# Local scores of some slots in another PSUM bank, and the channel mix in the same block as the experts

## What was changed

Local scores of slots 10 and 11 of every batch, and of slots 5 to 8 of the first, in which bank_W is unused, go to bank_W. The experts' unit 5 (two transposes, in slot 9) is turned in bank_W too, and both its copies are VectorE's. The waits follow: scores in bank_W no longer wait for the normed result, and turning the experts' probabilities in those slots no longer waits for the add of the mask.

The channel mix becomes part of the same block. The ReLU, square and split of its groups 0 and 1 are put between the copies of the last output product, which TensorE runs before groups 2 and 3; w_v is split with groups 2 and 3 and behind them. HH and HL take the memory of WQ and WK.

```diff
+
+
+def scores_in_w(t):
+
+    if not shared(t):
+        return False
+    b, s = slot_of(t)
+    return s >= 10 or (b == 0 and 5 <= s < 9)
+
+
+ALONG = 5
 
...
+
+    def s_bank(t):
+        return keep.bank_W if scores_in_w(t) else keep.bank_U
...
-        if shared(t):
+        if scores_in_w(t):
+            xb, s = slot_of(t)
+            if s == 5:
+                pe.wait_ge(e.k_kept, 4)
+            elif s == 10:
+                pe.wait_ge(e.y_lo, 3 * xb + 2)
+                for k in range(2):
+                    pe.wait_ge(e.pt_kept[k], MIXED * xb + ALONG + 1)
+        elif shared(t):
             pe.wait_ge(a.normed, results_to(t - LAG_WEIGH))
             if experts_turned(t - 1):
                 for k in range(2):
                     pe.wait_ge(e.pt_kept[k], experts_turned(t - 1))
-        ps_S = keep.bank_U
+        ps_S = s_bank(t)
         if v == 4:
             for p in range(2):
                 rows, q = slice(64 * p, 64 * p + 64), a.GQ[:, hf, p, :, :]
...
             if experts_turned(t - 1):
-                pe.wait_ge(e.pt_kept[0], experts_turned(t - 1))
+                pe.wait_ge(e.pt_kept[0], experts_turned(t - 1) - (1 if slot_of(t)[1] == 10 else 0))
         elif results_before(n) >= 2:
...
-        ps_S = keep.bank_U
+        ps_S = banks.s_bank(t)
         dve.wait_ge(a.scored, scored_to(t))
...
         elif b:
-            left(b - 1, (K1 + 1 if b == 1 else O0 + 7) - w)
+            pe.wait_ge(a.added, scored_to(FIRST_SLOT + SLOTS * b - 1))
+            for k in range(2):
+                pe.wait_ge(e.pt_kept[k], MIXED * (b - 1) + ALONG + 1)
             if w == 1:
                 pe.wait_ge(e.y_lo, 3 * b - 1)
...
             for k in range(2):
                 pe.wait_ge(e.pt_kept[k], MIXED * b + u)
+        if u == ALONG:
+            if b:
+                left(b, O0 + 7)
+            else:
+                pe.wait_ge(a.added, scored_to(FIRST_SLOT + 8))
+            for r in range(2):
+                last = nc.tensor.transpose(ps_W[:, 0, P * r:P * r + P], e.probs[:, u % 2, r, 0:P], keep.ident[:])
+            last.then_inc(e.turned, 1)
+            return
         if t is not None:
-            pe.wait_ge(a.added, scored_to(t))
+            if not scores_in_w(t):
+                pe.wait_ge(a.added, scored_to(t))
             pe.wait_ge(a.normed, results_to(t - LAG_WEIGH))
         if u == TAIL:
...
         if u == TAIL:
-            left(b, O0 + 6 if b else K1)
+            if b:
+                left(b, O0 + 6)
+            else:
+                pe.wait_ge(a.added, scored_to(FIRST_SLOT + 8))
             for ep in range(2):
                 for j in range(5):
...
         if u < 0:
+            return
+        if u == ALONG:
             return
         act.wait_ge(e.turned, MIXED * b + u + 1)
         if b or u:
...
             dve.wait_ge(a.w_split, len(keep.pieces))
+        if u == ALONG:
+            for r in range(2):
+                nc.vector.tensor_copy(e.PTs[:, r, 0, :], ps_W[:, 0, P * r:P * r + P]).then_inc(e.pt_kept[r], 1)
+            return
```

The part of the last batch's tail and of the channel mix (`relu`, `square_high`, `square_up` and `square_low` are the old instructions as functions):

```diff
             ex.keep_probs(B, 0)
+            c.relu(act, 0, 0)
             ex.y_high(B, 2)
             for n in range(8):
                 ex.keep_output(B, n)
+                if n == 1:
+                    c.square_high(act, 0, 0)
+                elif n == 3:
+                    c.relu(act, 0, 1)
+                elif n == 5:
+                    c.square_high(act, 0, 1)
+            c.scalar(act)
 
         @block.vector
         def _(dve):
...
             ex.y_low(B, 2)
-
-
-def channel_mix_phase(nc, keep, e, out):
+            c.square_up(dve, 0, 0)
+            c.square_low(dve, 0, 0)
+            c.square_up(dve, 0, 1)
+            c.square_low(dve, 0, 1)
+            c.vector(dve)
+
...
-        SPLIT_AT = ((), (0, 1, 2), (3, 4), (5, 6, 7))
+    SPLIT_AT, DONE = {2: (0, 1, 2), 3: (3, 4, 5), 4: (6, 7)}, 2
...
+    def relu(act, c, g):
+        n = size(c)
+        act.wait_ge(h_done, 4 * c + g + 1)
+        if c or g >= 2:
+            act.wait_ge(h_lo, 4 * c + g - 1)
+        made = keep.bank_A[:, 0:2 * n] if c == 0 and g == 0 else ps_H[:, g % 2, 0:2 * n]
+        nc.scalar.activation(square[:, g % 2, 0:2 * n], made, ACT.Relu).then_inc(relued, 1)
+
+    def square_high(act, c, g):
+        act.wait_ge(squared, 4 * c + g + 1)
+        if g == 0 and c:
+            act.wait_ge(v_done, 2 * c)
+        n = size(c)
+        nc.scalar.activation(HH[:, 2 * g:2 * g + 2, 0:n], square[:, g % 2, 0:2 * n].rearrange("p (k s) -> p k s", k=2),
+                             ACT.Copy).then_inc(h_hi, 1)
+
+    def scalar(act):
+        def split_weights(g):
+            for k in SPLIT_AT[g]:
+                act.wait_ge(keep.v_raw_loaded[k], 16)
+                nc.scalar.activation(PIECES[k][0], raw[:, k, :], ACT.Copy).then_inc(w_hi, 1)
+
+        for c in range(NC):
+            for g in range(0 if c else DONE, FC // 2):
+                relu(act, c, g)
+                if g > (0 if c else DONE):
+                    square_high(act, c, g - 1)
+                if c == 0:
+                    split_weights(g)
+            square_high(act, c, FC // 2 - 1)
+            if c == 0:
+                split_weights(FC // 2)
+            if c < NC - 1:
...
+    def square_up(dve, c, g):
+        n = size(c)
+        dve.wait_ge(relued, 4 * c + g + 1)
+        nc.vector.tensor_tensor(square[:, g % 2, 0:2 * n], square[:, g % 2, 0:2 * n], square[:, g % 2, 0:2 * n],
+                                ALU.mult).then_inc(squared, 1)
+
+    def square_low(dve, c, g):
+        n = size(c)
+        dve.wait_ge(h_hi, 4 * c + g + 1)
+        nc.vector.tensor_tensor(HL[:, 2 * g:2 * g + 2, 0:n], square[:, g % 2, 0:2 * n].rearrange("p (k s) -> p k s", k=2),
+                                HH[:, 2 * g:2 * g + 2, 0:n], ALU.subtract).then_inc(h_lo, 1)
+
+    def vector(dve):
...
+        def split_weights(g):
+            for k in SPLIT_AT[g]:
+                if k % 2:
+                    dve.wait_ge(w_hi, k + 1)
+                    nc.vector.tensor_tensor(PIECES[k][1], raw[:, k, :], PIECES[k][0], ALU.subtract).then_inc(w_lo[1], 1)
+
+        for c in range(NC):
+            for g in range(0 if c else DONE, FC // 2):
+                if g == 0 and c and c < NC - 1:
+                    mix_next(c + 1)
+                square_up(dve, c, g)
+                if g > (0 if c else DONE):
+                    square_low(dve, c, g - 1)
+                if c == 0:
+                    split_weights(g)
+            square_low(dve, c, FC // 2 - 1)
+            if c == 0:
+                split_weights(FC // 2)
+            if c == 0:
+                mix_next(1)
+            if c < NC - 1:
...
+            if c == 0:
+                pe.wait_ge(e.o_kept, 8 * B)
+                pe.wait_ge(w_lo[0], FC // 2)
+                pe.wait_ge(w_lo[1], FC // 2)
...
+        mw = Memory(nc, stack, "right")
+        WQ, WK = mw.sbuf("WQ", [P, 2, DC, 256], FP32R), mw.sbuf("WK", [P, 2, DC, 256], FP32R)
+        keep.WQH, keep.WQL, keep.WKH, keep.WKL = (t[:, k, :, :] for t in (WQ, WK) for k in range(2))
+        keep.HH, keep.HL = (t[:, :, :, :].rearrange("p a c n -> p (a c) n") for t in (WQ, WK))
         with ExitStack() as experts:
             me = Memory(nc, experts, "right")
-            keep.WQH, keep.WQL = me.sbuf("WQH", [P, DC, 256], FP32R), me.sbuf("WQL", [P, DC, 256], FP32R)
-            keep.WKH, keep.WKL = me.sbuf("WKH", [P, DC, 256], FP32R), me.sbuf("WKL", [P, DC, 256], FP32R)
```

More of the change, by code:

```diff
@@ L1319, in mix, with attention_and_experts @@
     last.then_inc(done, 1)
-def attention_and_experts(nc, keep, a, e, ins, mu_k, mu_r, w_k, w_r, w_v):
+def attention_and_experts(nc, keep, a, e, c, ins, mu_k, mu_r, w_k, w_r, w_v):
     last, last_step = B - 1, STEPS - 1
@@ L1350, in _ @@
                 sp.dma_start(keep.raw_v[:, f, :], w_v[P * f:P * f + P, :]).then_inc(keep.v_raw_loaded[f], 16)
+            c.sync(sp)
         @block.gpsimd
@@ L1373, in _ @@
                 nc.gpsimd.tensor_tensor(lo, raw[:, s % NRAW, :], hi, ALU.subtract).then_inc(w_lo, 1)
+            c.pool(pool)
         @block.tensor
@@ L1422, in _ @@
             pe.wait_ge(w_lo, len(pieces))
+            c.tensor(pe)
         @block.scalar
@@ L1523, in _, with channel_mix @@
             ex.y_low(B, 2)
-def channel_mix_phase(nc, keep, e, out):
+            c.square_up(dve, 0, 0)
[3 more added lines that the diff above has]
+            c.vector(dve)
+def channel_mix(nc, keep, e, m, out):
     T, CH, FF = B * S, FIRST, 1024
@@ L1536, in tiles @@
         return range(size(c) // P)
[L1538 to L1562, removed]
-        SPLIT_AT = ((), (0, 1, 2), (3, 4), (5, 6, 7))
[L1565 to L1640, removed]
-                    if c < NC - 1:
-                        act.wait_ge(mixed_r, c + 1)
-                        act.wait_ge(r_done, 2 * c + 2)
-                        nc.scalar.activation(XRH[:, :, 0:k], mixed[:, 1, :, 0:k], ACT.Copy).then_inc(xr_hi, 1)
-            @block.gpsimd
```

(165 more changed lines are left out.)

12 lines of the change are left out of this document (7 added, 5 removed).

## The computation

```python
def _attn_ref(q_l, k_l, v_l, q_g, k_g, v_g):
    ...
    out_g = np.matmul(sm(s_g), v_all)
    s_ll = scale * np.matmul(q_l, k_l.transpose(0, 1, 3, 2))
    mask = np.abs(pos[:, None] - pos[None, :]) <= window
    s_ll = np.where(mask, s_ll, -1000000000.0)
    s_lg = scale * np.matmul(q_l, k_g.transpose(0, 1, 3, 2))
    a_l = sm(np.concatenate([s_lg, s_ll], axis=-1))
    out_l = np.matmul(a_l, np.concatenate([v_g, v_l], axis=2))
    ...
def _moe_ref(x, w_gate, wq, wk, wv, wo):
    ...
    for e in range(E):
        q, k, v = x @ wq[e], x @ wk[e], x @ wv[e]
        scores = np.where(causal, -1000000000.0, scale * (q @ k.transpose(0, 2, 1)))
        ...
        ye = a @ v @ wo[e]
        ...
def _moe2_ref(x, mu_k, mu_r, w_k, w_v, w_r):
    ...
    xk = mu_k * x + (1.0 - mu_k) * x_prev
    xr = mu_r * x + (1.0 - mu_r) * x_prev
    k = np.maximum(xk @ w_k, 0.0)
    v = k * k @ w_v
    r = 1.0 / (1.0 + np.exp(-(xr @ w_r)))
    return (r * v).astype(np.float32)
```

## The kernel as it stood

| | before |
|---|---|
| median of 3 runs | 600.5 us (597.34 to 601.23) |
| profiled execution | 596.26 us, span 594.5 us |
| PE busy | 553.4 us (93%) |
| DVE busy | 316.9 us (53%) |
| ACT busy | 272.3 us (46%) |
| POOL busy | 125.6 us (21%) |
| granted TensorE clock, mean | 0.997 |

### One profiled run, no edit

How to read it: one execution, slowest core, us unless ns; L and a number is a source line. 1 busy time by engine, 2 the same in 40 slices (tenths; PEclk the granted TensorE clock), 3 DMA queues, 4 the chain that set the end, 5 groups by cost and what they waited for, 6 DMA issues and landing times. The chain is left out here.

```text
span 594.5 us, 15135 instructions
## 1 busy us (share of the span) xinstructions
PE 553.4 (93%) x6100; PEld 463.8 (78%) x6100; DVE 316.9 (53%) x795; ACT 272.3 (46%) x710; POOL 125.6 (21%) x220
## 2 busy tenths in 40 slices
PE   5887998879999889999999997999999999999997
PEld 3655885648877669866987786989898989898896
DVE  6687356673475643755284529645353627354311
ACT  4686456573575663665457545231322314140401
POOL 6857304121032120123256603000000000000000
PEclk9999999999999999999999998999999999999999
DMA  8668754064160232000112400100000000000000
GB/s 174 135 161 194 165 126 105 7 147 93 24 140 2 52 78 46 30 3 1 37 36 61 153 1 1 37 0 36 19 18 19 19 18 19 36 2 35 1 36 18
DMA packets 73444, 33.93 MB, mean 57 GB/s; under 512 B 66848, under 2 KB 66848, under 8 KB 73376
## 3 DMA queue, kind: packets, MB, share of 16 engines
q1 hardware_dynamic: 72320, 32.71, 22.4%
q10 hardware_dynamic: 1056, 0.26, 0.2%
HBM read 21.51 MB, written 4.46 MB: 44 GB/s over the span
## 5 line engine op out<-in xcount | busy, mean ns | idle before, releaser
L1624 ACT ACTIVATE square<-bank_S 128x512 f32<-128x512 f32 (+1 forms) x35 | 20.1, 574 | 141.5 <-PE bank_S L41 139.2
L39 PE MATMUL bank_S<-XH,w_kL 128*128 128x256 f32 (+1 forms) x280 | 78.7, 281 | 2.4 <-ACT square L1624 1.4
L41 PE MATMUL bank_S<-XH,w_kH 128*128 128x256 f32 (+1 forms) x280 | 78.3, 280 | 0.0
L40 PE MATMUL bank_S<-XL,w_kH 128*128 128x256 f32 (+1 forms) x280 | 78.3, 280 | 0.0
L39 PE MATMUL bank_W<-w_vH,HL 128*128 128x512 f32 x136 | 53.8, 395 | 3.0 <-DVE HL L1673 3.0
L39 PEld LDWEIGHTS bank_S<-XH,w_kL 128*128 128x128 f32 x280 | 52.7, 188 | 3.3 <-ACT square L1624 1.6
L40 PE MATMUL bank_W<-w_vL,HH 128*128 128x512 f32 x136 | 53.6, 394 | 0.0
L41 PE MATMUL bank_W<-w_vH,HH 128*128 128x512 f32 x136 | 53.5, 393 | 0.0
L40 PEld LDWEIGHTS bank_S<-XL,w_kH 128*128 128x128 f32 x280 | 52.7, 188 | 0.3
L41 PEld LDWEIGHTS bank_S<-XH,w_kH 128*128 128x128 f32 x280 | 52.7, 188 | 0.0
L1683 DVE TENSOR_TENSOR square<-square 128x512 f32<-128x512 f32 (+1 forms) x36 | 24.8, 692 | 42.6 <-ACT square L1624 42.2
(11 more groups left out here) (255 smaller groups left out, 1443.1 us busy)
## 6 DMA issues: line engine op xcount, KB each, us to landing
out_dram<-gate SPq DMA_DIRECT2D x17, 256.0 KB, 2.0
QKn<-in_k_l_dram SPq DMA_DIRECT2D x32, 128.0 KB, 3.0
QKn<-in_q_l_dram SPq DMA_DIRECT2D x30, 128.0 KB, 3.3
VW<-in_v_l_dram SPq DMA_DIRECT2D x32, 120.0 KB, 2.7
VW<-VW SPq DMA_DIRECT2D x18, 130.0 KB, 3.5
raw_b<-in_moe_w_k_dram SPq DMA_DIRECT2D x8, 256.0 KB, 2.9
raw_v_c<-in_moe_w_v_dram SPq DMA_DIRECT2D x8, 256.0 KB, 5.6
VW<-VW SPq DMA_DIRECT2D x6, 325.0 KB, 3.5
```

Source lines behind the costliest of these rows:

```text
L39: nc.tensor.matmul(out, al, bh, start=(starts and k == 0), stop=False)
L40: nc.tensor.matmul(out, ah, bl, start=False, stop=False)
L41: last = nc.tensor.matmul(out, ah, bh, start=False, stop=(ends and k == n - 1))
L1624: nc.scalar.activation(square[:, g % 2, 0:2 * n], made, ACT.Relu).then_inc(relued, 1)
```

## A guess before measuring

TensorE, busy 93% of the span, was taken to set the time, with gains only in its waits: 7 us in the shared slots plus 5 us where the channel mix begins, 600.5 less 12 is 588.5 us, 8 in 10 between 584 and 594.5.

## Timing with the edit

The kernel needs nearly the same time, 0.41% less.

| | before | changed |
|---|---|---|
| median of 20 runs each | 600.39 us (597.34 to 605.63) | 598.06 us (594.27 to 601.25) |
| ratio to before | | 0.9959, 95% interval 0.994 to 0.9977 |
| profiled execution, span | 594.5 us | 594.6 us |
| PE busy | 553.4 us (93%) | 557.7 us (94%) |
| granted TensorE clock, profiled execution | 0.997 | 0.991 |

The change makes the kernel 2.3 us faster by the medians, 0.4%, where 12 us were forecast.

The account below looks back on a forecast made before the run.

Parts of the forecast that it names:

- The waits for bank_U would go (9.0 us): Shared slots: TensorE's waits for bank_U before turning experts' probabilities (4.1, 2.1 us) and local scores (1.6, 1.2 us) disappear.
- Of these 9.0 us, 7 would stay won, the rest lost to VectorE's copy of the turned probabilities: Shared slots: 7 us gained; the rest returns as waits for VectorE's copy of the turned probabilities, above all in slot 11.
- the one return that the forecast had named: Shared slots: the experts' next unit still waits for VectorE's copy of the turned probabilities, behind the add and the maximum.
- Within the channel mix there was nothing for the change to take: Channel mix: TensorE's busy time fills the stretches, so the change gains nothing there.
- Where the mix begins, 5 us: Start of the channel mix: groups 0 and 1 done beside the outputs shorten TensorE's waits, 5 us taken as gain.
- The 1.44 us wait: Start of the channel mix: TensorE's 1.44 us wait for the first ReLU goes whole.
- The second, 3.04 us: Start of the channel mix: TensorE's 3.04 us wait for the last split of the squares, about as much saved by two groups less.
- The 1.7 us for slow matmuls behind the wait: Behind the second gap at the mix's start: some ten matmuls take 0.63 us, not 0.39, at a lower clock, about 1.7 us more.

## Looking back

### Why the prediction was wrong

The direction was right and the size was not: 12 us were forecast (588.5 us), 2.3 us came (600.39 to 598.06 us, ratio 0.9959). The main cause is that the change brought new costs of its own, which took most of its gain back. Two of them were taken out again by small edits. First, the waits removed in the shared slots came back as a wait of 2.1 us in slot 10 of two batches, for ScalarE's copy of the turned globals, and in smaller waits. Second, HH and HL, the stationary operand of the value product, moved to a start 32 bytes off a multiple of 64, and each of its 408 matmuls started 233 ns after the one before and not 227: 2.5 us. With both undone and all else kept, the kernel took 591.35 us, ratio 0.9862 (0.9827 to 0.9897), clear of the changed kernel's 0.9959 (0.994 to 0.9977). What each repair is worth alone is read from the traces, since the intervals of the timed runs meet.

**The waits for bank_U would go (9.0 us): right.** In the changed kernel's trace TensorE no longer waits for the add of the mask before it turns the experts' probabilities, nor for the normed result before the local scores.

**Of these 9.0 us, 7 would stay won, the rest lost to VectorE's copy of the turned probabilities: wrong, and the largest miss.** This step looked at one releaser and left out those hidden behind the old waits. `turn_back`, in which TensorE turns the result of attention back, writes to a bank from which ScalarE must first copy the turned globals, and that copy stands behind the experts' exponentials in ScalarE's order. In the trace before it ended at 124.64 us and `turn_back` ran at 124.79, a lead of 0.15 us. In the changed kernel TensorE was 2.44 us ahead at the local scores of that slot, idled 2.12 us for the copy, and was 0.38 us ahead behind it; in the next batch it idled 2.14 us. The waits before the values are weighed, for the copied probabilities, the one return that the forecast had named, grew by 1.2 us (1.6 to 2.8). So of the waits 9.5 us went (9.0 and one of 0.5 before the experts' last unit is turned), and 4.3 and 1.2 us came at these two places and some 1.2 us in smaller ones. From the first transposes after 56 us up to the hidden product TensorE's idle time fell by 2.4 us (18.3 to 15.9; by the listed waits 2.9, 17.8 to 14.9), and not by 7. With the copy put ahead of the exponentials its wait is gone, but about 1.2 us in each of the two batches remain, for VectorE's normed result: that edit is worth 2 us of waits (14.9 to 12.9). Timed, it brought the ratio from 0.9959 to 0.9899 (0.9848 to 0.9951), on four executions, and from 0.9907 to 0.9862 with HH and HL back at a multiple of 64; that is more than 2 us, and part of it is a higher clock in those executions. By itself, the part of the change with the scores took 598.36 us, ratio 0.9959 (0.9929 to 0.999).

**Within the channel mix there was nothing for the change to take: true, but it could give.** The memory lines of the diff were read as bookkeeping. By the order of allocation HH moved from byte 189120 of the partition to 221152, and the value product's matmuls last 396 ns and not 389; a chunk takes 27.99 us instead of 27.69, over 8.5 chunks some 2.5 us (0.30 times 8.5). Shown both ways: with 32 bytes of padding in the changed kernel the matmuls lasted 389 ns again and the mix from its first value matmul on took 224.01 us and not 226.52 (ratio 0.9907, 0.9872 to 0.9941); 32 bytes in the kernel before made it 396 ns and 602.42 us, ratio 1.0041 (1.0012 to 1.007).

**Where the mix begins, 5 us: a term too large.** The 1.44 us wait went whole, as forecast. The second, 3.04 us, was to go and became 1.80: VectorE had two groups of squares less, but w_v is now split with and behind the last two groups, and two of VectorE's splits, beside GpSimd's, took 3.49 us where a later one alone took 0.68. The stretch from the tail to the first value matmul became 2.9 us shorter (28.17 to 25.29). The 1.7 us for slow matmuls behind the wait were booked as a sure gain and are not: from 364 to 374 us the clock was granted at 0.83 with the mix changed alone, and at 1.00 in the changed kernel with padding, behind the same wait of 1.8 us. By itself the part with the mix took 600.06 us, ratio 0.9976 (0.9942 to 1.0011): its 2.9 us are nearly eaten by the 2.5 us of the value product.

**The sum, once more.** 2.4 to 2.9 us in the slots, 2.9 us where the mix begins, less 2.5 us in the value product, is 2.8 to 3.3 us, against a measured 2.3 us by the medians and 3.2 by the means (601.25 us over 46 executions of the kernel before, 598.01 over 20 of the changed one). So the traces account for the measured gain. Of the 9 us missed, over 4 are the returned waits of the slots, 2.5 the value product and 2 the start of the mix.

**The clock** is the trap in the comparison. The profiled execution of before had 0.997, the highest of its kernel; that of the changed kernel 0.991, with falls to 0.72 over 6 us and 0.57 over 8 us behind the two waits in slot 10. Read against each other, these two say that the slots won nothing (281.31 to 282.50 us up to the tail): 2.4 us of idle time won and some 3.6 us lost to the half clock. But the mean clock over many executions is 0.9890 before and 0.9886 changed, and within a kernel 0.001 goes with 0.5 to 0.7 us: the clock costs both kernels alike. The Trainium skill, page "TensorE: Matmul & The Clock Gate", section "What's actually happening", says that the throttled state is the default, that activity releases it, and that the window over which activity is watched runs free of the kernel's start. The traces agree in that the clock fell behind idle time of TensorE (to 0.72 over 6 us behind the wait of 2.12 us), and behind the same wait of 1.8 us in one execution and not in another. That the throttled state is the default no trace here shows: the granted clock is 1.00 from the first stretch on.

### What to carry to other kernels

Before counting a removed wait as a gain, look in the trace before at every engine that must have finished by the next instructions, and note by how much each was early; the smallest of these leads bounds what the removal is worth, unless that engine comes earlier too: here 0.15 us of lead, and 0.38 us won out of 2.44. When a diff moves buffers that TensorE reads, compare the start of each modulo 64 bytes before and after, and compare one steady period of the loop in both traces: 0.30 us in 27.69 is invisible in busy shares and was 2.5 us in the end. And compare the mean clock over all executions before any fall of the clock in one profile is put down to the change.

### What the runs showed of the hardware that was not expected

Matmuls with a stationary operand of 128x128 fp32r that starts at a multiple of 64 bytes, against a moving one of 512 columns, lasted 389 ns (a start to the next every 227 ns); 32 bytes off, 396 ns (233 ns). The records of the weight loads are 188 ns in both. No run was made for other offsets, but the gate product in the trace of the kernel before, with the same shapes, gives a hint: by the order of allocation its stationary operand XH starts 16 bytes over a multiple of 64 and XL 32 bytes over. The matmul with XL started 234 ns after the one before, those with XH 231 and 229 ns, between the other two. What makes the difference was not looked into.

The Trainium skill, page "SBUF — State Buffer", section "Specifications (TRN2)", gives SBUF cachelines of 16 bytes. Both starts of HH are multiples of 16, so that size alone does not tell them apart; the measured 7 ns do.
